# A recurrence and two MLPs on one core: the order of the first two units is changed

## The chip, the cores and the metric

One core of a Trainium2 chip runs the whole kernel. The metric is the device time of one launch in microseconds. Three runs of the kernel before took 1188.04, 1174.62 and 1179.17 us, median 1179.17. In the text all times are microseconds from the start of the profiled span unless they are marked ns.

## The reference

There are 4 batches, 8 heads, 768 tokens and 40 features of a head. For each batch and head a 40 x 40 state runs through the tokens, and the result is an input of two MLPs (320 -> 2048 -> 320 with leaky relu, then 320 -> 1536 -> 320 with a sigmoid gate).

```python
for t in range(S):
    y[:, :, t] = np.einsum('bhd,bhde->bhe', rt, state)
    Sa = np.einsum('bhde,bhe->bhd', state, at)
    state_decay = state * wt[:, :, None, :] - np.einsum('bhd,bhe->bhde', Sa, bt)
    state = state_decay + np.einsum('bhd,bhe->bhde', vt, kt)
h = x @ w_in;  x = np.maximum(0.01 * h, h) @ w_out
x = (1 / (1 + np.exp(-(x @ w_gate))) * (x @ w_val)) @ w_out2
```

## The kernel before, in words

**Chunks and units.** The recurrence is taken 64 tokens at a time. Such a piece is a chunk n (0 to 23), two chunks (2u and 2u+1) hold the two halves of a unit u (0 to 11) of the tokens' 128-blocks, and two units together give one block of x for the MLPs (blocks 0 to 5). In a chunk the features stand on the partitions of the lower and the upper half of the array, and eight groups q stand side by side, so each small step is 32 to 128 matmuls of 32 to 64 rows.

**Steps of a chunk** (names as in the code). `decay`: VectorE scans w to running products and their inverses. `a`, `b`, `k` are scaled by them, on VectorE at the start and on POOL from chunk 6 on (`pool_a`, `pool_b`, `pool_k`). `pe_a_ka` multiplies b with a, the products p (evicted by `act_a` into `p_sb`, stored to DRAM as `p_dram`), and k with a, ka (masked by `dve_ka`). p comes back in another layout as `p_unit` (`load_p`); from it VectorE computes the inverse T of a unit triangular matrix column by column (`inverse_columns`, two instructions for each of 31 columns, `t_unit`). T is stored (`store_t`) and loaded again in the products' layout (`load_t`, `t_sb`). `rhs`, `first`, `cross`, `ut_u` solve with T; `kb` turns k and b into token order (`kb_tok`); `st` forms the new state (`dve_st`), with the rows of v and u in `v_nu`; `vrur` gives v r and u r (masked by `dve_vrur`); `y` sums the output, `dve_y` scales it, and `store_y` stores it to x1.

**Order.** Each of the five engines runs a list written out by hand. SyncE's list is `sync_program`, and since an engine's list is in order, a wait at its head holds all that stands behind it. Its DMAs all go into one hardware queue. The first two units run in `tensor_start`, `scalar_start` and `vector_start`, before the MLPs, and there chunks 1 and 3 have tiles and banks of their own (`second_half`), in places that later hold weights: `spare_a` is under the third down weights (down 3), `spare_b` under down 2, `spare_c` under up 3, `spare_d` under down 1. From unit 2 (`START`) on there is a loop over units g and eight slots s, and the steps m of the first MLP (`up_products`, `down_products`; 16 for a block) are dealt to the slots by `STEPS` and `mlp_steps`. The PSUM banks of a step and the order in which steps take a bank are a table (`START_BANKS`, `START_ORDER`), from which every wait for a bank is counted.

**Weights.** Float32 weights and x are split into a high part (ScalarE, `split_hi`, `act_x`) and a low part (VectorE, `split_lo`, `dve_x`). There are 8 pieces (0: up 0, 1: down 0, 2: up 1, 3: up 2, 4: up 3, 5: down 1, 6: down 2, 7: down 3), loaded on POOL's queue into four stages, so piece 4 waits until piece 0 is split, and so on. `fill` issues products of the unit matrix whose result nobody reads.

**DMA waits that matter here.** `load_k` and `load_b` wait until the k,b products of the unit before are out. `load_late` (v, r, v_nu) waits for the y products of the unit before. `load_p` waits for all stores of p, and with it the T of units before. `load_x` waits until all four y of its block are stored. `act_t_unit` clears T for a later unit and waits until the one before is stored.

## Time and profile before

| | before |
|---|---|
| median of 3 runs | 1179.17 us |
| profiled execution, its time | 1177.58 us |
| profiled execution, its span | 1175.9 us |
| TensorE matmul busy | 1069.4 us (91%) |
| VectorE busy | 598.2 us (51%) |
| ScalarE busy | 396.8 us (34%) |
| POOL busy | 82.9 us (7%) |
| the chain that ended last | PE 75%, issue 12%, DVE 7% |
| mean granted TensorE clock | 0.939 |

A busy share of 91% is the mean of a start in which TensorE waits often and a long rest in which it hardly waits. So the page alone doesn't tell what a change of the first units is worth; the timelines of the first 300 us do. "PE" is a matmul record, "SPq" an issue by SyncE, "issue" a time in which an engine waited for nothing that the profile shows.

### The profile page before, as it was taken

Reading aid. Unit: us, or ns where it says so; the run is one execution under the profiler, and the core shown is the slowest. Engines: PE = TensorE matmul, PEld = TensorE weight load, DVE = VectorE, ACT = ScalarE, POOL = GpSimd, SP = SyncE. Lnnn points to the kernel's source line nnn. Section 1 sums busy time; section 2 is a strip of 40 time slices with the busy share of each in tenths; the row PEclk is TensorE's granted clock in tenths of the full one; section 3 lists DMA queues with packets and bytes.
Section 4 is the critical chain, followed back from the end, with each engine's and each line's share of the span. In section 5 each row is a group of like instructions: output and inputs, shape, how many; then the busy total and the mean of one; then the engine's idle time right before and its main releaser. Section 6 shows DMA issues by size and latency. Waiting matters only on the chain.

```text
span 1175.9 us, 35933 instructions
## 1 busy us (share of the span) xinstructions
PE 1069.4 (91%) x15838; PEld 912.9 (78%) x15838; DVE 598.2 (51%) x1323; ACT 396.8 (34%) x780; POOL 82.9 (7%) x84
## 2 busy tenths in 40 slices
PE   4686497877999999999999999999999999999998
PEld 4676376666778787877778787888888888888887
DVE  8863764656866776686756232443323232322322
ACT  2034242323534433354334334553322222222322
POOL 0001002020210102020200000000000000000000
PEclk8587697969999999999999999999999999999999
DMA  6557224345452543444251305230010102010000
GB/s 188 154 166 213 56 38 135 65 131 128 139 148 56 163 114 118 93 152 114 84 135 53 72 9 167 100 98 23 12 48 1 59 1 59 1 59 1 23 1 23
DMA packets 134986, 99.80 MB, mean 85 GB/s; under 512 B 96560, under 2 KB 111920, under 8 KB 134832
## 3 DMA queue, kind: packets, MB, share of 16 engines
q1 hardware_dynamic: 132384, 85.06, 26.7%
q0 software_dynamic: 2448, 12.45, 3.0%
q8 instruction: 125, 2.05, 0.7%
q14 instruction: 29, 0.24, 0.1%
HBM read 78.61 MB, written 18.87 MB: 83 GB/s over the span
## 4 chain that ended last, share of the span: by engine, by line
PE 75%; issue 12%; DVE 7%; ACT 2%; DMA 1%; SPq 1%; POOL 1%; ACTq 0%; DVEq 0%; POOLq 0%
PE pair_low L872 12%; PE pair L925 11%; PE pair_low L925 6%; PE bank L925 6%; PE bank L944 3%; PE bank L945 3%; PE bank L943 3%; DVE prod L1449 3%; PE pair_low L889 2%; DVE t_unit L1453 2%; PE bank L845 2%; PE bank L834 2%; PE bank L687 2%; PE pair_low L890 1%; PE pair_low L891 1%
## 5 line engine op out<-in xcount | busy, mean ns | idle before, releaser
L1499 DVE TENSOR_TENSOR g_lo<-g_full,g_hi 128x512 fp32r<-128x512 f32 x168 | 123.1, 733 | 233.1 <-ACT g_hi L1191 232.9
L1191 ACT CAST g_hi<-g_full 128x512 fp32r<-128x512 f32 x168 | 104.4, 621 | 134.7 <-DVE g_full L1551 131.6
L872 PE MATMUL pair_low<-x_hi,w_up 128*128 128x512 f32 x440 | 129.4, 426 | 19.5 <-issue 18.8
L1184 ACT ACTIVATE g_full<-pair_low 128x512 f32<-128x512 f32 x88 | 52.7, 599 | 221.0 <-PE pair_low L872 204.0
L872 PEld LDWEIGHTS pair_low<-x_hi,w_up 128*128 128x128 f32 x440 | 80.8, 196 | 38.8 <-issue 19.6
L1449 DVE TENSOR_TENSOR prod<-t_unit,p_unit 128x126 f32<-128x126 f32 (+22 forms) x341 | 96.9, 284 | 17.4 <-DMA p_unit<-p_dram 7.4
L1453 DVE TENSOR_TENSOR t_unit<-t_unit,prod 128x126 f32<-128x126 f32 (+22 forms) x341 | 93.6, 275 | 11.7
L1551 DVE TENSOR_TENSOR g_full<-pair,h_sb 128x512 f32<-128x512 f32 x36 | 24.9, 692 | 112.7 <-PE pair L925 112.0
L872 PE MATMUL pair_low<-x_lo,w_up 128*128 128x512 f32 x264 | 78.1, 406 | 0.0
L1551 DVE TENSOR_TENSOR g_full<-bank,h_sb 128x512 f32<-128x512 f32 x36 | 24.9, 692 | 94.6 <-PE bank L925 86.3
L925 PE MATMUL pair<-x_hi,up 128*128 128x512 f32 x240 | 62.8, 391 | 0.0
L872 PEld LDWEIGHTS pair_low<-x_lo,w_up 128*128 128x128 f32 x264 | 52.1, 197 | 12.0
L925 PEld LDWEIGHTS pair<-x_hi,up 128*128 128x128 f32 x240 | 44.1, 188 | 7.9
L399 POOL TENSOR_TENSOR k_sb<-k_sb,inv 128x512 f32<-128x512 f32 x20 | 25.1, 1258 | 340.3 <-DMA k_sb<-in_kF 326.1
L1256 ACT ACTIVATE h_sb<-pair_low 128x512 f32<-128x512 f32 x36 | 21.5, 598 | 75.2 <-PE pair_low L925 75.2
L889 PE MATMUL pair_low<-g_hi,w_dn 128*128 128x512 f32 x96 | 40.1, 417 | 7.1 <-DVE g_lo L1499 7.1
L944 PE MATMUL bank<-dn,g_hi 128*128 128x320 f32 x144 | 44.5, 309 | 0.0
L945 PE MATMUL bank<-dn,g_lo 128*128 128x320 f32 x144 | 44.5, 309 | 0.0
L943 PE MATMUL bank<-dn,g_hi 128*128 128x320 f32 x144 | 44.4, 309 | 0.0
L693 PE MATMUL bank<-a_sb,k_sb 40*64 40x64 f32 x704 | 29.7, 246 | 15.8 <-DVE k_sb L1437 8.5
L1256 ACT ACTIVATE h_sb<-pair 128x512 f32<-128x512 f32 x36 | 21.6, 599 | 56.6 <-PE pair L925 56.6
L925 PE MATMUL pair<-x_lo,up 128*128 128x512 f32 x144 | 40.4, 389 | 0.0
(244 smaller groups left out, 2565.1 us busy)
## 6 DMA issues: line engine op xcount, KB each, us to landing
b_sb<-in_bF SPq DMA_DIRECT2D x12, 512.0 KB, 5.3
a_sb<-in_aF SPq DMA_DIRECT2D x24, 256.0 KB, 5.4
k_sb<-in_kF SPq DMA_DIRECT2D x12, 512.0 KB, 3.9
v_sb<-in_vF SPq DMA_DIRECT2D x12, 512.0 KB, 6.1
r_sb<-in_rF SPq DMA_DIRECT2D x12, 512.0 KB, 8.0
p_unit<-p_dram SPq DMA_DIRECT2D x22, 256.0 KB, 4.2
w_raw<-in_wF SPq DMA_DIRECT2D x19, 260.0 KB, 3.9
stage<-in_w_out POOLq DMA_DIRECT2D x7, 640.0 KB, 6.1
```

What stands on the lines that cost most here:

```text
L872: last = nc.tensor.matmul(up_bank(m)[:], lhs, rhs, start=(e == 0), stop=(e == len(products) - 1))
L889: nc.tensor.matmul(bank[1 + kk][:], w_high, hi, start=(f == 0), stop=False)
L925: last = nc.tensor.matmul(o[:], lhs, rhs, start=(x == 0), stop=(x == len(products) - 1))
L943: nc.tensor.matmul(o, g_hi[:, par, tok], wt[:, 0, f % GT], start=(f == 0), stop=False)
L944: nc.tensor.matmul(o, g_hi[:, par, tok], wt[:, 1, f % GT], start=False, stop=False)
L945: last = nc.tensor.matmul(o, g_lo[:, par, tok], wt[:, 0, f % GT], start=False, stop=(f == NF2 - 1))
L1184: nc.scalar.activation(g_full[:], up_bank(m)[:], ACT.Lrelu).then_inc(g_ready, 1)
L1191: nc.scalar.copy(g_hi[:, m % 2], g_full[:]).then_inc(g_hi_ready, 1)
L1449: nc.vector.tensor_tensor(terms, target[:, 0:m, t:t + 1].to_broadcast([P, m, rest]), source[:, t, t + 1:C].unsqueeze(1).to_broadcast([P, m ...
L1453: nc.vector.tensor_tensor(target[:, 0:m, t + 1:C], target[:, 0:m, t + 1:C], terms, ALU.add).then_inc(column_ready, 1)
L1499: nc.vector.tensor_tensor(g_lo[:, m % 2], g_full[:], g_hi[:, m % 2].bitcast(F32), ALU.subtract).then_inc(g_lo_ready, 1)
L1551: nc.vector.tensor_tensor(g_full[:], bank[(5, 6)[m % 2]][:], h_sb[:, m % 2], ALU.mult).then_inc(g_ready, 1)
```

## The change

The products of `first` of unit 1 now follow right behind `rhs` of that unit. Behind them come `vrur` of unit 0, `cross` of unit 1, `y` of unit 0, and later `kb` of unit 1 and `a` of chunks 4 and 5. The k a products of chunks 4 and 5 move from the end of the start into step 1 of the MLP, the products of a for chunks 6 and 7 to steps 4 and 7, and step 7 of the MLP from slot 1 to slot 0 of unit 2. ScalarE's and VectorE's splits are spread over their lists, between the steps for which they wait. y of chunk 3 goes to `p_sb[:, 1]` instead of `spare_b`; it waits for the stores of p, the split of down 2 waits for 64 instead of 128 of y's stores, and `act_a` of chunk 7 waits for y 3's store. SyncE loads k and b for the next units (k 3 and b 4, k 4 and b 5, k 5 and b 6) ahead of the stores of T (of p of chunk 6 the first time) instead of at the start of the following unit. Fills are fewer in most places, and 30 stand at the end of the start.

```diff
         def y_of(n):
+            if n == 3:
+                return p_sb[:, 1]
@@ START_ORDER
-                       ("ut", 0), ("u", 0), ("ut", 1), ("u", 1), ("st", 0), ("st", 1), ("vrur", 0), ("vrur", 1),
-                       ("rhs", 2), ("rhs", 3), ("y", 0), ("y", 1), ("sn", 2), ("sn", 3),
-                       ("a", 4), ("a", 5), ("kb", 2), ("kb", 3),
-                       ("first", 2), ("first", 3), ("ut", 2), ("u", 2), ("ut", 3), ("u", 3), ("st", 2), ("st", 3),
-                       ("vrur", 2), ("vrur", 3), ("y", 2), ("y", 3), ("ka", 4), ("ka", 5), ("a", 6), ("kb", 4),
-                       ("kb", 5), ("a", 7)]
+                       ("ut", 0), ("u", 0), ("ut", 1), ("u", 1), ("st", 0), ("st", 1),
+                       ("rhs", 2), ("rhs", 3), ("first", 2), ("first", 3), ("vrur", 0), ("vrur", 1), ("y", 0), ("y", 1),
+                       ("sn", 2), ("sn", 3), ("ut", 2), ("u", 2), ("ut", 3), ("u", 3), ("kb", 2), ("kb", 3),
+                       ("st", 2), ("st", 3), ("a", 4), ("a", 5), ("vrur", 2), ("vrur", 3), ("y", 2), ("y", 3),
+                       ("ka", 4), ("ka", 5), ("kb", 4), ("kb", 5), ("a", 6), ("a", 7)]
-        STEPS = {(2, 0): [0, 1, 2, 3, 4, 5, 6], (2, 1): [7], (2, 2): [], (2, 3): [8], (2, 4): [], (2, 5): [9],
+        STEPS = {(2, 0): [0, 1, 2, 3, 4, 5, 6, 7], (2, 1): [], (2, 2): [], (2, 3): [8], (2, 4): [], (2, 5): [9],
@@ sync_program
-            load_w(sp, 6)
             store_y(sp, 0)
             store_y(sp, 1)
+            load_w(sp, 6)
...
             load_a(sp, 8)
+            load_k(sp, 3)
+            load_b(sp, 4)
             store_p(sp, 6)
...
             for g in range(START, NU):
                 n = 2 * g
-                load_k(sp, g + 1)
-                load_b(sp, g + 2)
+                if g > START + 2:
+                    load_k(sp, g + 1)
+                    load_b(sp, g + 2)
...
                 store_p(sp, n + 5)
+                if g < START + 2:
+                    load_k(sp, g + 2)
+                    load_b(sp, g + 3)
                 store_t(sp, g + 1)
@@ tensor_start
-            fill(pe, 18, "kb", 1)
+            fill(pe, 14, "kb", 1)
...
             pe_st(pe, 1)
-            pe_vrur(pe, 0)
-            pe_vrur(pe, 1)
-            fill(pe, 3, "ut", 0)
+            fill(pe, 4, "first", 0)
             pe_rhs_begin(pe, 2)
             pe_rhs_begin(pe, 3)
             pe_rhs_end(pe, 2)
             pe_rhs_end(pe, 3)
+            pe_first(pe, 2)
+            pe_first(pe, 3)
+            pe_vrur(pe, 0)
+            pe_vrur(pe, 1)
+            pe_cross(pe, 2)
+            pe_cross(pe, 3)
             pe_y_end(pe, 0)
             pe_y_end(pe, 1)
             pe_sn(pe, 2)
             pe_sn(pe, 3)
+            pe_ut_u(pe, 2)
+            pe_ut_u(pe, 3)
+            pe_kb(pe, 2)
+            pe_kb(pe, 3)
+            pe_st(pe, 2)
+            pe_st(pe, 3)
             pe_a_ka(pe, 4, None)
             pe_a_ka(pe, 5, None)
-            pe_kb(pe, 2)
-            pe_kb(pe, 3)
-            pe_first(pe, 2)
-            pe_first(pe, 3)
-            fill(pe, 2, "kb", 2)
-            pe_cross(pe, 2)
-            pe_cross(pe, 3)
-            fill(pe, 3, "kb", 2)
-            pe_ut_u(pe, 2)
-            pe_ut_u(pe, 3)
-            fill(pe, 3, "kb", 2)
-            pe_st(pe, 2)
-            pe_st(pe, 3)
             pe_vrur(pe, 2)
             pe_vrur(pe, 3)
-            fill(pe, 3, "ut", 2)
+            fill(pe, 2, "ut", 2)
...
             pe_y_end(pe, 3)
-            pe_a_ka(pe, None, 4)
-            pe_a_ka(pe, None, 5)
+            fill(pe, 30, "ut", 2)
@@ tensor_program
                         if (g, s, m) == (START, 0, 1):
-                            pe_a_ka(pe, 6, None)
+                            pe_a_ka(pe, None, 4)
+                            pe_a_ka(pe, None, 5)
...
-                        if (g, s, m) == (START, 0, 6):
-                            pe_a_ka(pe, 7, None)
+                        if (g, s, m) in ((START, 0, 4), (START, 0, 7)):
+                            pe_a_ka(pe, 6 + m // 7, None)
@@ act_a
+            if n == 7:
+                act.wait_ge(y_stored, 32 * 4)
@@ split_hi
             elif pieces[i] == ("down", 2):
                 act.wait_ge(t_stored, 64)
-                act.wait_ge(y_stored, 32 * 4)
+                act.wait_ge(y_stored, 32 * 2)
@@ scalar_start, behind act_t_unit(act, 2)
+            split_hi(act, 0)
+            split_hi(act, 1)
             act_rhs(act, 2)
             act_rhs(act, 3)
+            act_first(act, 2)
+            act_first(act, 3)
+            split_hi(act, 2)
+            act_cross(act, 2)
+            act_cross(act, 3)
+            split_hi(act, 3)
             act_sn(act, 2)
             act_sn(act, 3)
+            act_u(act, 2)
+            act_u(act, 3)
+            act_kb(act, 2)
+            act_kb(act, 3)
+            act_ut(act, 2)
+            act_ut(act, 3)
             act_a(act, 4)
             act_a(act, 5)
-            for i in range(4):
-                split_hi(act, i)
-            act_kb(act, 2)
-            act_kb(act, 3)
-            act_first(act, 2)
...
             for i in range(4, 8):
                 split_hi(act, i)
@@ scalar_program: act_a 6 moves from step 2 to 5, act_a 7 from step 6 to 7
@@ dve_y
+            if n == 3:
+                dve.wait_ge(p_stored, 128 * 3)
@@ vector_start
             dve_a(dve, 4)
+            split_lo(dve, 0)
+            split_lo(dve, 1)
+            dve_y(dve, 0)
+            dve_y(dve, 1)
             dve_decay(dve, 5)
             dve_b(dve, 5)
             dve_a(dve, 5)
-            dve_y(dve, 0)
-            dve_y(dve, 1)
-            for i in range(4):
-                split_lo(dve, i)
+            split_lo(dve, 2)
+            split_lo(dve, 3)
             dve_st(dve, 2)
             dve_st(dve, 3)
             dve_vrur(dve, 2)
             dve_vrur(dve, 3)
+            split_lo(dve, 4)
+            split_lo(dve, 5)
             dve_y(dve, 2)
             dve_y(dve, 3)
+            split_lo(dve, 6)
+            split_lo(dve, 7)
+            dve_decay(dve, 6)
             inverse_first(dve, 2)
-            for i in range(4, 8):
-                split_lo(dve, i)
-                inverse_columns(dve, 2, 2 * i - 8, 2 * i - 6)
-            dve_decay(dve, 6)
-            dve_ka(dve, 4)
-            dve_ka(dve, 5)
+            inverse_columns(dve, 2, 0, 8)
             dve_x(dve, 0)
@@ vector_first_steps
             dve_g_low(dve, 0)
-            inverse_columns(dve, 2, 12, 17)
+            dve_ka(dve, 4)
+            dve_ka(dve, 5)
+            inverse_columns(dve, 2, 12, 16)
...
             dve_g_low(dve, 5)
+            dve_g_low(dve, 6)
             dve_decay(dve, 8)
-            dve_g_low(dve, 6)
+            dve_g_low(dve, 7)
```

## Rows read from the trace of the kernel before

**Rows 1.** The page's head.
```profile
span 1175.9 us, 35933 instructions
```
**Rows 2.** Busy time in a stretch: PE, PEld, DVE, ACT, POOL, PEclk, DMA, GB/s.
```profile
125.60:141.00 15.40, 0.05 (x1) 0.08 (x1) 14.85 (x33) 5.36 (x6) 2.77 (x2) 0.56 0.30 87
```
**Rows 3.** Chain that ended last, 60 to 175: start, length, what.
```profile
95.03 2.34 PE bank L756 x64
...
133.01 1.67 ACT x_hi L1200 x3
...
140.95 3.70 PE pair_low L872 x8
...
167.29 1.81 PE pair_low L872 x8
```
**Rows 4.** Timeline of VectorE, 107 to 141: start, length, what [idle before].
```profile
107.88 0.49 DVE L1469 TENSOR_TENSOR u_first<-pair,st_sb 128x320 f32<-128x320 f32 x1 [10.23 <-PE pair L807]
...
114.02 1.28 DVE L1483 TENSOR_TENSOR spare_a<-bank,mask 128x512 f32<-128x512 f32 x2
...
137.88 2.97 DVE L1505 TENSOR_TENSOR x_lo<-x_f,x_hi 128x512 fp32r<-128x512 f32 x3
```
**Rows 5.** Waits from 125.6 to 141: total, times, longest.
```profile
ACT w_dn L1236 <- DMA x<-spare_b: 15.9, 1, 15.9
```
**Rows 6.** TensorE's waits from 172 to 302.
```profile
PE bank L687 <- POOL a_sb L385: 12.5, 3, 5.7
PE pair_low L889 <- DVE g_lo L1499: 3.3, 1, 3.3
```
**Rows 7.** Timeline of SyncE's issues, 83 to 138.
```profile
86.73 0.59 SPq L455 DMA_DIRECT2D w_raw<-in_wF  x1
...
102.84 1.54 SPq L521 DMA_DIRECT2D p_unit<-p_dram  x2
...
106.05 0.38 SPq L472 DMA_DIRECT2D b_sb<-in_bF  x1
...
126.53 0.94 SPq L557 DMA_DIRECT2D x_f<-x  x2
```
**Rows 8.** DMA issues from 83 to 94: count, KB each, us to landing.
```profile
w_raw<-in_wF SPq DMA_DIRECT2D x1, 260.0 KB, 6.4
```
**Rows 9.** TensorE's groups by form, 122.5 to 126: busy, mean ns.
```profile
L693 PE MATMUL pair<-a_sb,k_sb 40*64 40x64 f32 x64 | 2.5, 240 | 0.0
```
**Rows 10.** DMA issues from 224 to 240.
```profile
t_dram<-t_unit SPq DMA_DIRECT2D x2, 128.0 KB, 2.8
```
**Rows 11.** DMA issues from 102.5 to 110.
```profile
b_sb<-in_bF SPq DMA_DIRECT2D x1, 512.0 KB, 7.8
```
**Rows 12.** DMA issues from 126 to 132.
```profile
x_f<-x SPq DMA_DIRECT2D x2, 128.0 KB, 3.5
```
**Rows 13.** Chain that ended last, 172 to 196.
```profile
177.59 0.53 SPq L479
...
182.71 8.63 DMA w_raw<-in_wF
```
**Rows 14.** DMA issues from 41 to 56.
```profile
t_dram<-t_unit SPq DMA_DIRECT2D x2, 128.0 KB, 7.7
```
**Rows 15.** Timeline of SyncE's issues, 224 to 300.
```profile
275.24 1.28 SPq L530 DMA_DIRECT2D t_dram<-t_unit  x2
...
280.83 1.81 SPq L521 DMA_DIRECT2D p_unit<-p_dram  x2
...
289.79 1.38 SPq L479 DMA_DIRECT2D k_sb<-in_kF  x1
```
**Rows 16.** Timeline of VectorE, 274 to 304.
```profile
278.69 0.68 DVE L1493 TENSOR_TENSOR y_sb<-bank,decay 128x512 f32<-128x512 f32 x1
...
286.29 0.19 DVE L1449 TENSOR_TENSOR prod<-t_unit,p_unit 128x31 f32<-128x31 f32 x1 [6.91 <-DMA p_unit<-p_dram]
...
293.56 0.68 DVE L1499 TENSOR_TENSOR g_lo<-g_full,g_hi 128x512 fp32r<-128x512 f32 x1
```

More of the change, by code:

```diff
@@ L1313, in scalar_program @@
                         act_g(act, m)
-                        if (g, s, m) == (START, 0, 2):
-                            act_a(act, 6)
                         if (g, s, m) == (START, 0, 3):
```

17 lines of the change are left out of this document (6 added, 11 removed).

## The prediction

> **What bounds the kernel now.** Read in this order: the page's head, the sums by stretch, the chain of waits, the waits by engine, the two timelines (SyncE and VectorE), and last the DMA answers. The profiled execution has a span of 1175.9 us [rows 1] and took 1177.58 us; the median of the three runs is 1179.17, 1.6 above it. My sum is made against 1177.58. A measurement of this kernel can tell about 1% (12 us) from no change.
>
> From about 302 us on TensorE is dense and at full clock, and the diff touches nothing there. So only the place of two points counts: the first up product (140.95), and the point at about 302 from which TensorE never waits for long.
>
> Ahead of the first point TensorE does nothing for 15.4 us, while VectorE is busy 14.85 of 15.40 [rows 2]. The reader is to see that this is one VectorE queue: the splits of weights 4 to 7, decay 6, eight inverse columns, two k a masks, the three x_lo, ending at 140.85, and the product starts 0.1 later [rows 3, 4]. The queue begins at 123.9, behind y of chunk 3. ScalarE stood 15.9 us at the split of down 2 until that y was stored [rows 5], but VectorE's own splits stood behind that y too, so this wait alone is worth nothing; it counts only together with the new order.
>
> Between 172 and 302 TensorE waits 12.5 us for the scaled a of POOL (5.7, 5.7 and the rest 1.1), and once 3.3 for g_lo [rows 6].
>
> **Start: the first up product.** Four fills fewer ahead of the first products of unit 0 help a little and are not counted. The vrur products of unit 0 and the first and cross products change places. On the way to y of chunk 1, whose end starts the late loads of unit 1 (v, r, v_nu), the first and cross products now come ahead. 64 such products took 2.34 at half clock [rows 3], so some 1.3 at full, twice: the loads start 2.6 later. In the old trace they are through when the w load behind them lands, 86.73 + 6.4 = 93.1 [rows 7, 8]; so v_nu is there by 95.7 with no more traffic than before. But w_split now rises early, and the loads of stages 4 and 5 (1.4 MB, POOL's queue) run beside it. I take 97.5, bounds 95.7 and 101.
>
> The state products need v_nu. From them to the end of the vrur masks the old trace needs 115.3 - 107.9 = 7.4 and 0.9 for the product itself [rows 4]; a of chunks 4 and 5 now stands between, 64 products at about 2.5 [rows 9] and one ScalarE copy. That makes 97.5 + 8.3 + 2.9 = 108.7. Behind it comes the VectorE queue of before: 123.9 to 140.85, 17.0, less two k a masks and plus two y, each pair 1.3 as the pair of masks at 114.02 [rows 4]: 125.7. Splits 4 and 5 now cover the wait for the y products, which is most of the gain.
>
> The other way to x: a of chunk 5 is evicted at about 105 (97.5, 128 products and two copies), and with issues and a landing like T's 2.8 [rows 10] p of unit 2 is stored about 108.5. The load of p_unit, then a, v_tok, k and b follow; in the old trace that took 102.84 to 106.05 + 7.8 = 113.9, so 11.0 [rows 7, 11]. The y stores, issued at 113, now stand behind these on SyncE's queue: 119.5. Reading back takes 126.53 to 128.2 + 3.5, 5.2 [rows 7, 12]; then 1.67 for x_hi and 1.0 for the last of the three x_lo [rows 3, 4], and 1.0 for the stores: 128.4. This is the later one. One issue gap as TensorE has them in this stretch adds about 1. **129.5 instead of 140.95: -11.5**; bounds 124 (no queueing, -17) and 135 (v_nu at 101, and a gap of 3, -6). The new wait of y of chunk 3 for p_stored costs nothing if the p stores land by 111; behind it in VectorE's queue stand two splits, and the act of chunk 7's p waits for its store, long done by then. The 30 fills end before 128 and cost nothing; the 8 us after the y products are still empty, so I expect the first product at half clock as now, 3.70 instead of 1.81 [rows 3]; if the fills hold the clock, 1.8 less.
>
> Here the Trainium skill can be set against the rows. The old trace shows SyncE's loads by themselves, never beside two stage loads. "DMA: Bandwidth & Descriptors", section "Queues, rings and completion order", says that an engine with work from several queues takes them in turn, packet by packet. By that rule SyncE's 1.34 MB get half of the 210 GB/s of rows 13, 12.7 us, v_nu is ready at 99.3, and the sum would be 1.8 higher than mine. No row of before has both in flight.
>
> **First steps, to state products of unit 2.** One more step is ahead of the a of chunk 7: eight up products at 1.81 and eight down products of the same size, 3.6 [rows 3]. The k a products of chunks 4 and 5, free before in the idle stretch, now stand among the steps: 2.5 [rows 9]. Act of p 7, its stores, the load of p_unit, the late loads and w of chunk 9 keep their order; decay 9 started when that w landed, 191.34, and the state followed it. From 177.59 to there 2.9 MB went by [rows 13]; k and b (1.05 MB) are now gone from them, by share 4.7 with their issues. Sum **+1.4**, bounds -1 and +4. The 5.7 of POOL's wait is thus no gain here: the w load covers it.
>
> **k 4 and b 5 ahead of the store of T 3.** The second 5.7 goes: k now comes ahead of T's load, p_unit, w and y. In VectorE's program the last columns of unit 3 stand behind y of chunk 5, so its k,b products are done before T, and SyncE waits for nothing. But T's store stands behind 1 MB. T landed 2.8 after issue alone [rows 10] and 7.7 behind a row of loads [rows 14]: between 0 and 4.9 later. I take 1.9, since half of the megabyte has gone when T is issued. TensorE waits for this T, so **-3.8**, bounds -5.7 and -0.8.
>
> **k 5 and b 6 ahead of the store of T 4.** Here the order is the other way: all columns of unit 4 are done before y of chunk 7. The loads wait for the k,b products of chunk 9, and these for the bank that y 7 empties: 279.4 + 1.2 (64 small products at full clock, as above) = 280.6, and T, ready at 275.24 [rows 15, 16], is held 5.4, with two issues 6.4, with the queue as above 8.3. Queued behind it on SyncE: T's load, p_unit of unit 5 (280.83), w, y 7, x of block 1. VectorE already stands 6.91 for that p_unit, and its 26 column instructions are ahead of the g_lo at 293.56 for which TensorE waits 3.3 [rows 6, 15, 16]. So the 3.3 become 11.6. Saved is the last 1.1 of POOL's wait (k came with an issue at 289.79 [rows 15]). 8.3 - 1.1 = 7.2; the longer stop leaves the products behind it at half clock, 0.8 (bounds 0 and 4). **+8.0**, bounds +5 and +14. Up product 16 needs x of block 1, also 8 late, but this fits under the same stop.
>
> From unit 5 on the loads stand where they stood: 0.
>
> **Sum**: -11.5 + 1.4 - 3.8 + 8.0 = -5.9; 1177.6 - 5.9 = 1171.7, say **1172**.
>
> **Rivals.**
> A. *The start gains all it can.* No queueing of x or v_nu: 124 to 125. T 4 costs only its wait, +6. Then -16 + 1.4 - 3.8 + 6 = -12.4: 1165. For it: in the old trace the splits and x_lo have no dependence but the queue. Against: the y stores meet k and b.
> B. *Slower: T 4 held at SyncE.* Place: store of T 4. Price: 5.4 + 1.0 + the full 4.9 behind the megabyte, less 1.1, and 4 for half clock: 14.2; T 3 by the same queue only -0.8. Sum -11.5 + 1.4 - 0.8 + 14.2 = +3.3: 1181. It decides from a price of 14 on when the start gains 11.5, from 8 on when it gains 6 (rival C).
> The rule on the same page and section of the Trainium skill, that each DMA engine takes one queue's descriptors in ring order, speaks for B; rows 14 agree (7.7 against 2.8).
> C. *The start moves little.* v_nu at 101, an issue gap of 3, x behind the loads: 135, -6 + 1.4 - 3.8 + 8 = -0.4: 1177. The change then only trades one wait for the other.
> D. *No cost at T 4*: VectorE has slack in its columns after all; -11.5 + 1.4 - 5.7 - 1.1 = -17: 1161. Against it stands the row of 6.91.
>
> **Chances.** Forecast (1168 to 1176) 0.42; A 0.24; D 0.08; C 0.14; B 0.12. Some of the forecast's lower end is faster by over 1% (below 1167.4 against the median 1179.17), hardly any; over 1191 only B with C together. Faster 0.34, within 1% 0.60, slower 0.06. Range: A and C inside, half of B and D out: 1160 to 1181; the likeliest case's own range is 1168 to 1176.
>
> **What would show it.** First up product at 124 to 135; in the waits up to it, x_lo waiting for x_hi (x read back late) means the DMA way was the later one. Start of the late loads of unit 1 at about 86. The wait for scaled a gone at all three places. Store of T 3 landing over 4 after issue; store of T 4 issued after the k,b products of chunk 9; VectorE's wait for p_unit of unit 5 near 15 instead of 6.91, TensorE's for g_lo near 11. Wrong would be: T 4 issued before k 5, or a first product later than 135.

## The result: 0.8% slower, 1187.5 us against 1179.2

The changed kernel takes 1187.49 us (median of 14 runs, 1182.74 to 1193.39), the kernel before 1179.15 beside it; the ratio is 1.008, 95% interval [1.005, 1.011]. The forecast was 1172. The profiled execution took 1192.23 us with a span of 1190.5, 14.6 us longer than the profiled one of before, where the medians differ by 8.3: single executions scatter by 5 us and more to either side, so the traces say where the time lies and the medians how much it is. One of the 14 executions of the kernel before took 2389.13 us; such slow ones are not among those that the ratio compares.

First lines of the page of the changed kernel, with the row of one DMA queue (packets, MB, share):

```profile
span 1190.5 us, 36003 instructions
...
PE 1081.6 (91%) x15874; PEld 925.3 (78%) x15874; DVE 591.5 (50%) x1323; ACT 396.8 (33%) x780; POOL 83.2 (7%) x84
...
q8 instruction: 126, 2.06, 0.7%
```

The last row I had read past in the page of before (125 packets there). It becomes the key to TensorE's gaps: 15874 products by 126 packets are 126 products to a packet of 16 KB.

These times (us from the span's start) are read from the two traces:

| point | before | after | forecast |
|---|---|---|---|
| late loads of unit 1 issued | 83.7 | 91.1 | 86 |
| v_nu of unit 1 there | 92.7 | 102.6 | 97.5 |
| state products of unit 1 start | 107.0 | 102.8 | 97.5 |
| v r masks of chunk 3 end | 115.3 | 114.8 | 108.7 |
| y of chunk 3 ends | 123.9 | 122.2 | |
| first up product | 140.95 | 137.12 | 129.5 |
| from there to VectorE's state of unit 2 | 53.2 | 63.9 | +1.4 |
| end of inverse 3 to scaled a of chunk 10 | 17.6 | 14.3 | -3.8 |
| end of inverse 4 to up product 16 | 26.6 | 34.5 | +8.0 |

**The start.** The chain of waits from 60 to 140 (start, length, what), where before [rows 3] had VectorE's queue:

```profile
83.04 1.65 issue
...
87.87 3.19 PE bank L852 x64
...
92.65 9.99 DMA v_nu<-in_vN
...
114.52 3.57 PE bank L841 x64
118.09 3.43 PE bank L852 x64
...
122.58 5.12 DMA x<-p_sb
...
129.35 4.25 DMA x_f<-x
133.63 1.67 ACT x_hi L1206 x3
135.29 1.83 issue
137.12 2.90 PE pair_low L879 x6
```

The reader is to see three things: v_nu takes 10 us to come, the y products of unit 1 (lines 841 and 852) run at half clock, 7.0 us for 128 (7.2 in the kernel before), and y stored and x read back take 5.1 and 4.3. TensorE's longest gap doesn't stand in this chain, since the wait for v_nu lies over it. Its row in TensorE's timeline:

```profile
99.35 0.32 PE L715 MATMUL bank<-ident,b_sb 40*64 40x40 f32 x1 [4.43 <-issue]
```

It falls in the middle of the k,b products, between two that wait for nothing. And the stretch in front of the first up product, as [rows 2] (busy time of PE, PEld, DVE, ACT, POOL, then PEclk, DMA, GB/s):

```profile
121.50:137.10 15.60, 6.89 (x60) 6.71 (x61) 14.94 (x29) 4.20 (x5) 6.25 (x4) 0.82 0.57 178
```

VectorE is as full as before; the fills ended at 128.4 and TensorE then stands 8.7 us, so the first up products still run at half clock (the eight take 3.75).

**The first steps.** SyncE's issues from 140 to 200:

```profile
170.29 1.80 SPq L513 DMA_DIRECT2D p_dram<-p_sb  x4
172.19 1.27 SPq L531 DMA_DIRECT2D t_dram<-t_unit  x2
176.85 1.90 SPq L542 DMA_DIRECT2D t_sb<-t_dram  x4
178.80 0.49 SPq L456 DMA_DIRECT2D w_raw<-in_wF  x1
179.33 1.92 SPq L513 DMA_DIRECT2D p_dram<-p_sb  x4
184.50 1.12 SPq L522 DMA_DIRECT2D p_unit<-p_dram  x2
```

The store of p of chunk 6 stands at 170.29 (before 154.86), since its products now come in step 4 and its eviction in step 5. Behind this store in SyncE's list stands T of unit 2, ready at 163.5 and issued at 172.2, then its load, then w of chunk 8, which VectorE waits for (its waits from 60 to 320: total, times, longest):

```profile
DVE restart L1411 <- DMA w_raw<-in_wF: 16.2, 2, 8.5
DVE prod L1457 <- DMA p_unit<-p_dram: 16.0, 1, 16.0
```

**T 3 and T 4.** SyncE's issues from 232 to 306:

```profile
232.87 0.35 SPq L480 DMA_DIRECT2D k_sb<-in_kF  x1
...
233.80 1.28 SPq L531 DMA_DIRECT2D t_dram<-t_unit  x2
239.39 1.92 SPq L542 DMA_DIRECT2D t_sb<-t_dram  x4
...
286.18 0.35 SPq L480 DMA_DIRECT2D k_sb<-in_kF  x1
...
287.80 1.55 SPq L531 DMA_DIRECT2D t_dram<-t_unit  x2
293.57 1.93 SPq L542 DMA_DIRECT2D t_sb<-t_dram  x4
```

Inverse 3 ends at 233.78: T 3 isn't held and only lands later (5.6 after its issue, before 3.5). Inverse 4 ends at 280.64: T 4 is held 7.2 behind k and b. VectorE pays for it at p_unit, 15.96 instead of 6.91 [rows 16], and TensorE at g_lo, 4.7 instead of 3.3. TensorE's waits from 60 to 320:

```profile
PE pair L726 <- ACT kb_tok L1137: 11.0, 2, 5.9
PE pair_low L879 <- issue: 8.7, 1, 8.7
PE pair_low L896 <- DVE g_lo L1509: 6.5, 2, 4.7
PE pair L814 <- DMA v_nu<-in_vN: 6.2, 2, 5.5
...
PE bank L694 <- POOL a_sb L386: 4.4, 1, 4.4
```

Of the 12.5 for the scaled a [rows 6] 4.4 are left, and in place of the rest stand waits for v_nu and for kb_tok.

### The profile page after: what moved, and what is told of

It is laid out like the page before. It is cut to its first block, busy times and chain, and to the rows that moved or that the text cites. A ratio compares the mean times of both kernels' runs of the same rounds, so it can differ in the third digit from the quotient of the medians.

```text
span 1190.5 us, 36003 instructions
## 1 busy us (share of the span) xinstructions
PE 1081.6 (91%) x15874; PEld 925.3 (78%) x15874; DVE 591.5 (50%) x1323; ACT 396.8 (33%) x780; POOL 83.2 (7%) x84
## 4 chain that ended last, share of the span: by engine, by line
PE 81%; DMA 6%; DVE 5%; issue 4%; ACT 2%; SPq 2%; ACTq 0%; DVEq 0%
PE pair_low L879 13%; PE pair L932 11%; PE pair_low L932 6%; PE bank L932 5%; PE bank L952 3%; PE bank L951 3%; PE bank L950 3%; PE bank L852 2%; PE bank L827 2%; PE pair_low L896 2%; DVE t_unit L1461 2%; DVE prod L1457 2%; PE bank L841 2%; PE bank L694 2%; DMA v_nu<-in_vN 2%
## 5 line engine op out<-in xcount | busy, mean ns | idle before, releaser
L1457 DVE TENSOR_TENSOR prod<-t_unit,p_unit 128x126 f32<-128x126 f32 (+22 forms) x341 | 91.1, 267 | 27.0 <-DMA p_unit<-p_dram 16.9
L1461 DVE TENSOR_TENSOR t_unit<-t_unit,prod 128x126 f32<-128x126 f32 (+22 forms) x341 | 96.9, 284 | 11.7
L726 PEld LDWEIGHTS pair<-st_sb,a_sb 40*64 40x64 f32 x704 | 26.7, 146 | 20.0 <-ACT kb_tok L1137 11.8
L726 PE MATMUL pair<-st_sb,a_sb 40*64 40x40 f32 x704 | 31.3, 237 | 11.9 <-ACT kb_tok L1137 11.0
```

Of the source, the lines that this page charges most:

```text
L726: return nc.tensor.matmul(rhs_place(n, q)[half(i)], a_sb[half(i, D), n % 5, q], st_sb[half(i, D), n % 2, q], start=(q == TQ // 2), stop=la ...
L1457: nc.vector.tensor_tensor(terms, target[:, 0:m, t:t + 1].to_broadcast([P, m, rest]), source[:, t, t + 1:C].unsqueeze(1).to_broadcast([P, m ...
L1461: nc.vector.tensor_tensor(target[:, 0:m, t + 1:C], target[:, 0:m, t + 1:C], terms, ALU.add).then_inc(column_ready, 1)
```

## The experiments

Fifteen kernels. Times are medians, ratios against the kernel before beside them on the same chip.

| kernel | median | ratio, 95% interval |
|---|---|---|
| after | 1187.5 | 1.008 [1.005, 1.011] |
| e1 all k,b loads in their old places | 1189.9 | 1.010 [1.005, 1.015] |
| e2 k 5, b 6 in their old place | 1181.5 | 1.005 [1.002, 1.008] |
| e3 a of chunk 6 evicted early | 1186.6 | 1.009 [1.005, 1.013] |
| e4 before, k,b early | 1177.7 | 1.000 [0.997, 1.003] |
| e5 = e2 and e3 | 1180.5 | 1.002 [0.998, 1.005] |
| e6 = e5, y of unit 0 first | 1179.8 | 0.999 [0.996, 1.002] |
| e7 = e5, x ahead of k 2, b 3 | 1179.1 | 1.001 [0.998, 1.004] |
| e8 = e5, stage loads behind v_nu | 1179.6 | 1.000 [0.998, 1.003] |
| e9 before, k 3 to b 5 early | 1168.7 | 0.994 [0.992, 0.997] |
| e10 = e8 without 38 fills | 1168.0 | 0.994 [0.991, 0.997] |
| e11 before, splits alone | 1175.4 | 0.998 [0.995, 1.001] |
| e12 = e8, w of chunk 6 later | 1176.4 | 0.999 [0.997, 1.001] |
| e13 before without 42 fills | 1182.2 | 1.004 [1.002, 1.007] |
| e14 = e9, splits, without 42 fills | 1175.5 | 0.998 [0.995, 1.000] |
| e15 after without 38 fills | 1181.3 | 1.002 [1.000, 1.004] |

### The loads of k and b

**e1**, on the changed kernel:

```diff
-            load_k(sp, 3)
-            load_b(sp, 4)
             store_p(sp, 6)
...
-                if g > START + 2:
-                    load_k(sp, g + 1)
-                    load_b(sp, g + 2)
+                load_k(sp, g + 1)
+                load_b(sp, g + 2)
...
-                if g < START + 2:
-                    load_k(sp, g + 2)
-                    load_b(sp, g + 3)
```

> The changed kernel with the loads of k and b of units 3 to 6 back in their old places in SyncE's list; everything else of the change stays. Theory Q (SyncE's in-order list): T 4 is issued within 0.2 us of its last column again (7.2 in the changed kernel), VectorE's wait for p_unit of unit 5 falls from 16.0 to about 7, TensorE's for g_lo from 4.7 to about 3; the waits for POOL's scaled a come back (5.7 and 1.1). Net: 9 back at T 4, 3.3 lost at T 3, 1 lost in the first steps: 4 to 6 faster than the changed kernel, about 1183. Rival C (the loss is clock and issue gaps behind the new order of the start): no more than 2 faster, 1186 or more.

My theory had forecast 4 to 6 us faster than the changed kernel, and that was a miss. T 4 is issued at 288.00, at once behind inverse 4 (287.97), but no time is gained: TensorE's wait for the scaled a is 17.9 us in all, with one of 10.6, and inverse 3 ends at 238.3 instead of 233.8. So what the early loads save at T 3 and what they cost at T 4 weigh about the same, and the whole change isn't slow because of them.

**e2**, only the last of the three pairs back (`if g > START + 1`, `if g < START + 1`):

> The changed kernel with only k of unit 5 and b of unit 6 loaded at the old place, so T 4's store has nothing ahead of it; k 3, b 4, k 4, b 5 stay early. Theory Q: only the hold at T 4 goes, the 3.3 at T 3 stay: 7 to 9 faster than the changed kernel, about 1180, and about 3 faster than the kernel with all loads in the old places. Rival: if the queue behind loads (a landing later by 2) and not the wait for the k,b products of chunk 9 (5.4) is what costs at T 4, T 3 costs as much as it gains and this kernel equals the one with all loads in old places.

Measured 1181.5: 6.0 less than the changed kernel by the medians, 3.5 by the ratios (1.005 against 1.008), so the sign is as expected and the size smaller than the 7 to 9 forecast. T 4 is issued at 274.42 behind inverse 4's end at 274.39, and up product 16 is at 304.0 instead of 315.2.

**e4**, the early loads alone on the kernel before:

> The kernel before with nothing but the early loads of k and b. Theory Q: gains 3.3 at T 3 and up to 1.3 in the first steps, loses 8 at T 4: 2 to 5 slower than the kernel before, about 1182. Rival (early loads are good, the changed start spoils them): 5 or more faster than the kernel before, since its 12.5 us of waits for POOL's a go.

No difference, 1177.7, where I had expected 2 to 5 slower. The trace shows that this is a sum of two. SyncE's issues from 262 to 290:

```profile
273.41 0.35 SPq L479 DMA_DIRECT2D k_sb<-in_kF  x1
...
274.83 1.54 SPq L530 DMA_DIRECT2D t_dram<-t_unit  x2
```

Inverse 3 had ended 6.7 us earlier than before (219.8 for 226.55; 1.7 of them were there at the first up product already, 139.3 for 140.95, ahead of anything that the edit touches), and inverse 4 ended at 267.88, 7.3 earlier, but its T was held to 274.83, and up product 16 came at 303.2 (before 301.85).

**e9** keeps the first two pairs early and leaves k 5, b 6 behind T 4:

```diff
             load_a(sp, 8)
+            load_k(sp, 3)
+            load_b(sp, 4)
             store_p(sp, 6)
...
-                load_k(sp, g + 1)
-                load_b(sp, g + 2)
+                if g > START + 1:
+                    load_k(sp, g + 1)
+                    load_b(sp, g + 2)
...
+                if g < START + 1:
+                    load_k(sp, g + 2)
+                    load_b(sp, g + 3)
                 store_t(sp, g + 1)
```

> The kernel before with k and b of two places alone moved ahead of the T stores (k 3 with b 4, k 4 with b 5); k 5 and b 6 stay behind T 4. With k 5 early as well, the same kernel had gained 6.7 us at the end of inverse 3 (219.82 for 226.55) and then lost it again, 6.9 us, at the store of T 4. My theory, that the hold of T 4 is a cost of k 5 and b 6 alone: the 6.7 us stay, less the last 1.1 us of the wait for scaled a; T 4 is issued within 0.1 us of inverse 4's end, up product 16 starts at about 296 and the median is some 5 to 6 us below before's, ratio 0.995. Rival, that VectorE's columns and the loads of unit 5 set that point anyway: up product 16 at 300 to 302 and no difference.

1168.66, ratio 0.9942 [0.9919, 0.9965]: it beats both kernels. SyncE's timeline from 262 to 290:

```profile
266.55 1.28 SPq L530 DMA_DIRECT2D t_dram<-t_unit  x2
271.61 2.75 SPq L541 DMA_DIRECT2D t_sb<-t_dram  x4
...
283.42 0.55 SPq L479 DMA_DIRECT2D k_sb<-in_kF  x1
```

T 4 goes out 0.03 after inverse 4 (266.52), up product 16 starts at 295.3, 6.6 earlier than before (1.9 of them from the first up product, at 139.1). TensorE still waits, from 172 to 302:

```profile
PE pair_low L895 <- DVE g_lo L1505: 6.7, 1, 6.7
PE pair L813 <- DMA v_nu<-in_vN: 6.2, 2, 3.9
```

The 12.5 for the scaled a have become 6.2 for v_nu and 3.4 more for g_lo: half of what the wait seemed to be worth.

### The first steps

**e3**, on the changed kernel (with ScalarE's eviction in step 2 instead of 5 and the bank order to match):

```diff
                             pe_a_ka(pe, None, 5)
+                            pe_a_ka(pe, 6, None)
...
-                        if (g, s, m) in ((START, 0, 4), (START, 0, 7)):
-                            pe_a_ka(pe, 6 + m // 7, None)
+                        if (g, s, m) == (START, 0, 7):
+                            pe_a_ka(pe, 7, None)
```

> The changed kernel with the a products of chunk 6 back in step 1 (behind the k a products) and their eviction in step 2; step 7 stays in slot 0. Theory Q: store of p 6, T 2's store and load and the load of w 8 are issued long before p 7 and no longer stand ahead of it, so from the first up product to the state products of unit 2 it takes 55 to 58 us instead of 63.9 (53.2 in the kernel before): 5 to 8 faster than the changed kernel, about 1181. Rival D (the late loads of unit 2 are slow by themselves, whatever stands ahead of them): still 62 or more, 1186 to 1188.

From the first up product to VectorE's state 56.4 us, as expected (63.9 after, 53.2 before). SyncE's timeline from 140 to 200:

```profile
156.60 2.02 SPq L513 DMA_DIRECT2D p_dram<-p_sb  x4
161.71 1.26 SPq L531 DMA_DIRECT2D t_dram<-t_unit  x2
```

T of unit 2 is out at 161.7 instead of 172.2. In the median nothing sure of it arrives (1186.6, ratio 1.009), where I had expected about 1181: the hold of T 4 is still there, 7.1.

**e5** takes both cures.

> The changed kernel with both cures: a of chunk 6 in step 1 and its eviction in step 2, and k 5, b 6 at their old place. Theory Q says that the two losses stand one behind the other and add: up product 16 starts near 300 (315.2 in the changed kernel, 301.9 before), 11 to 13 faster than the changed kernel, 1175 to 1177, so within 0.3% of the kernel before. If the two cures overlap (one hides the other's loss), 1181 or more.

1180.5, ratio 1.002: 7 us better than the changed kernel, 3.5 to 5.5 more than I expected. So these two steps together are the loss against before (by the ratios e2 alone gives back 0.3 of the 0.8%, e3 alone nothing); but the rest of the change, its start and two pairs of early loads (which alone give e9's 0.9942), is worth nothing together. I took that as pointing to the start, but the traces of e5 and e9 say otherwise:

| point | e9 | e5 | e5 against e9 |
|---|---|---|---|
| first up product | 139.1 | 134.6 | -4.5 |
| VectorE's state of unit 2 | 192.0 | 191.2 | -0.9 |
| end of inverse 3 | 221.0 | 223.8 | +2.8 |
| end of inverse 4 | 266.5 | 271.2 | +4.7 |
| up product 16 | 295.3 | 300.4 | +5.1 |

The start of e5 is ahead, and it loses behind it: 3.6 us in the first steps, 3.7 up to inverse 3 and 1.9 up to inverse 4. In these last two stretches stand two gaps of TensorE in the middle of a group of equal products, which e9 doesn't have at 0.5 us or more. e5's timeline of TensorE, 204 to 207 and 242 to 245:

```profile
205.61 0.25 PE L800 MATMUL pair<-rhs_sb,t_sb 64*64 64x40 f32 x1 [2.85 <-issue]
...
243.29 0.33 PE L800 MATMUL pair<-rhs_sb,t_sb 64*64 64x40 f32 x2 [2.04 <-issue]
```

They belong to the gaps of the section on the grid below.

### The start

How far single executions scatter is to be known first. The changed kernel, e1, e2, e3 and e5 have the same lists up to the first up product, and it starts at 137.1, 137.4, 136.9, 136.9 and 134.6; before, e4 and e9 are equal up to there too, with 140.95, 139.3 and 139.1. So a difference of under 3 us between two traces at this point shows nothing by itself.

Three kernels each take one suspect out of e5.

**e6**, v r, u r and y of unit 0 ahead of the first products of unit 1:

```diff
             pe_st(pe, 0)
             pe_st(pe, 1)
-            fill(pe, 4, "first", 0)
+            pe_vrur(pe, 0)
+            pe_vrur(pe, 1)
+            fill(pe, 3, "ut", 0)
             pe_rhs_begin(pe, 2)
...
+            pe_y_end(pe, 0)
+            pe_y_end(pe, 1)
             pe_first(pe, 2)
```

> The kernel with both cures, and in the start the v r products and y of unit 0 back ahead of the first products of unit 1 (TensorE: v r, right sides, y, first, cross); splits, kb, a and the rest of the order stay as changed. Theory L (late loads): the start gains only 3.8 because y of chunk 1 ends 7.4 later and v, r, v_nu of unit 1 are loaded behind it. Then v_nu lands near 94 instead of 102, the masks of chunk 3 end near 107 and the first up product starts at 129 to 131: 6 to 8 faster than the kernel with both cures, 1169. Rival X (the reading back of x behind k and b sets the start): the first product comes no more than 3 earlier.

The late loads go out at 84.4 and v_nu is there at 95.2, but the state products start at 103.7 and the first up product at 136.95. The theory that late loads set the start falls. The chain of waits from 80 to 106 shows what stands there instead:

```profile
87.09 2.38 issue
...
93.84 2.11 issue
...
99.60 2.30 issue
```

**e7**, the loads of k 2 and b 3 behind x:

```diff
-            load_k(sp, 2)
-            load_b(sp, 3)
             store_y(sp, 2)
             store_y(sp, 3)
             load_x(sp, 0)
+            load_k(sp, 2)
+            load_b(sp, 3)
```

> The kernel with both cures, with y 2 and 3 stored and x of block 0 read back ahead of the loads of k 2 and b 3 in SyncE's list. Rival X: x lands at 129.5 to 130.5 instead of 132 to 133.6, and the first up product starts 2 to 3 earlier, as far as VectorE's list allows; k 2 then lands near 137, and POOL's scaling of it may hold the k a products of step 1 by 1 to 3. Theory L: 0 to 2 faster than the kernel with both cures in the whole.

First up product at 132.8, 1.8 earlier than e5's 134.6, and no difference in the median. The stretch that the edit touches is 2.3 shorter (19.7 from the end of chunk 3's masks to the first product, 22.0 in e5), so the reading back of x is part of the wait, as rival X says, but within the scatter.

**e8**, the stage loads of pieces 4 to 7 held back:

```diff
                 pool.wait_ge(w_split, i - 3)
+                pool.wait_ge(v_nu_loaded, 64)
```

> The kernel with both cures, where POOL's loads of weight pieces 4 to 7 also wait until v_nu of unit 1 is in. If packets of the two queues take turns on the DMA engines, v_nu of unit 1 lands 9.0 to 9.5 after the first of the late loads (11.4 now, 9.0 in the kernel before), the first up product starts about 2 earlier. If they don't disturb each other, it stays at 11.4. The pieces themselves land by 111, in time for their splits.

v_nu lands 6.6 us after the first late load is issued, against 11.2 in e5, which differs in this edit alone. Over all the kernels these loads take 10.8 to 11.9 with stage loads in flight (eight kernels) and 6.6 to 9.0 without (nine), so the stage loads cost 2 to 5 us. But the state products start at 101.8, as in e5: TensorE comes to them no earlier, and the first up product, at 138.5, is not earlier than e5's either but 3.9 later. TensorE's gap in the k,b products:

```profile
99.05 0.33 PE L716 MATMUL bank<-ident,b_sb 40*64 40x40 f32 x1 [4.03 <-issue]
```

**A grid.** Ahead of which of TensorE's products, counted from the first of the program, are there gaps of over 0.3 us in the stretch from 60 to 126, and how long are they?

```
product        724   850  1101  1227  1353  1479  1605  1730  1854
before               3.4         0.6         3.4         1.1   2.9
after                4.1   0.4   1.6               4.4   1.0
e1             1.6   4.4   1.2                     4.1   0.7
e4                   2.6         0.9   0.5   1.6               2.4
e5                   3.8   1.1                     3.8
e6             2.9   1.2         1.0   2.4   2.1   2.3   0.4
e8                   3.8   0.9   1.3               4.0   3.3
```

The order of the products differs, but the gaps are at the same numbers, 124 to 126 apart or twice that: as many products as one packet of the instruction queue holds. (Left out are gaps ahead of a step's first product, which waits for another engine or a load: 588, 1512, 1698, 1981.) So I formed theory G: TensorE comes to the end of the instructions it has and waits for the next packet.

The kept traces have the packets' own times, and they bear it out. DMA of the changed kernel, 96 to 98.2, in its gap from 94.9 to 99.35:

```profile
q8 instruction: 1, 0.02, 2.8%
```

This packet is through at 97.8, and TensorE goes on 1.5 us later. The seventeen traces have 71 gaps of over 1.4 us on the grid between 60 and 300 us (ahead of a step's first product not counted). In every one of them one such packet ends, 1.2 to 1.7 us before TensorE goes on.

**e10** takes away products ahead of the gaps, on e8:

```diff
-            fill(pe, 24)
...
-            fill(pe, 14, "kb", 1)
```

> On the kernel with the stage loads held back (k 5 in its old place, a of chunk 6 early): the 24 fills at the very start and the 14 ahead of the first products of unit 0 are left out, that is 76 of TensorE's products, 1605 - 76 of which lay ahead of its longest issue gap. Theory G, the gaps lie on a grid in TensorE's instruction stream (in ten kernels they are at products 724, 850, 1101, 1227, 1353, 1479, 1605, 1730, steps of 125 to 126, whatever stands there): the gap stays at product 1605, now 111 products into the k,b products instead of 35, and is shorter, 2.4 instead of 4.0, since TensorE comes to it 1.6 later; state products of unit 1 start at 99 to 100 instead of 101.8, and the first up product up to 2 us earlier than 138.5, unless the lower clock without fills takes it back. Rival W, the gap belongs to the work that stands there: it stays 35 products into the k,b products, and the state products stay at 101 to 102.

TensorE's timeline from 93 to 100.6:

```profile
95.38 0.33 PE L798 MATMUL pair_low<-t_sb,spare_a 64*40 64x64 f32 x2 [2.90 <-issue]
...
99.66 0.22 PE L716 MATMUL bank<-ident,b_sb 40*64 40x40 f32 x1 [0.63 <-issue]
```

The gaps are at products 1478 and 1604, the second 110 products into the k,b products where it was 35: the place in the stream decides, not the work. State products at 100.3, first up product at 135.1 (138.5 in e8, but 134.6 in e5, which has the fills). By the ratios it is 7.8 us faster than e8, more than the 3.4 of the start: behind the start, from up product 16 (300.1) to the end, its trace takes 864.5 us against 874 to 877 in before, after and e8, without the two short stretches at half clock that each of these has there. Why it does is open.

**e12**, w of chunk 6 behind the load of p_unit, on e8:

```diff
-            load_w(sp, 6)
             store_p(sp, 4)
             store_p(sp, 5)
             load_p(sp, 2)
+            load_w(sp, 6)
```

> On the kernel with the stage loads held back until v_nu is there: the load of w of chunk 6 (0.79 MB), which SyncE issues right behind the late loads of unit 1, stands behind the load of p_unit of unit 2. Theory F, TensorE's next instructions come in by the same DMA engines and wait among the loads: with neither stage loads nor w in flight ahead of product 1605 the gap of 4.0 us there falls to 2 or less, and the state products of unit 1 start at 98 to 99.8 instead of 101.8. Rival, the gap does not depend on the traffic: it stays at 4 and the state products at 101.5 to 102. Elsewhere w of chunk 6 lands some us later, which decay 6 does not need before 126; the time within 2 us of the same kernel without this edit.

```profile
97.88 0.25 PE L716 MATMUL bank<-ident,b_sb 40*64 40x40 f32 x1 [3.30 <-issue]
```

The gap is 3.3 for 4.0, the state products start at 100.35, and there is no gap at product 1730 (3.3 in e8). That lies between theory and rival and shows neither: e8 itself, with the stage loads away, has no shorter gap at 1605 than e5 (4.0 against 3.8), and e5, with all the loads in flight, has no gap at product 1730 either. v, r, v_nu and the y stores were in flight in all of them.

**e11**, the splits alone, on the kernel before (with y of chunk 3 in the other tile and its two waits):

```diff
             dve_vrur(dve, 3)
+            split_lo(dve, 4)
+            split_lo(dve, 5)
             dve_y(dve, 2)
             dve_y(dve, 3)
-            inverse_first(dve, 2)
-            for i in range(4, 8):
-                split_lo(dve, i)
-                inverse_columns(dve, 2, 2 * i - 8, 2 * i - 6)
+            split_lo(dve, 6)
+            split_lo(dve, 7)
             dve_decay(dve, 6)
+            inverse_first(dve, 2)
+            inverse_columns(dve, 2, 0, 8)
```

> One part of the change alone on the kernel before: y of chunk 3 in the other tile with its two waits, and VectorE's splits 4 to 7 around y of chunks 2 and 3, ahead of the inverse columns; the order of all products, of SyncE's list and of ScalarE as before. Theory S, all that the change gained at its start comes from these splits and the new order of the products brought nothing: y of chunk 3 still ends at 123.9, splits 4 and 5 (3.5 us) are out of the queue behind it, first up product at 137.4 (before 140.95, after 137.12), the time 2 to 4 us below before's, ratio 0.997 to 0.998. Rival O, the order of the products was needed for it: first up product at 139.5 or later.

First up product at 134.1: 6.9 earlier than before, 3.0 earlier than with the whole change. Its chain from 114 to 140, and below it the same products in the chain of the kernel before:

```profile
114.86 1.92 PE bank L836 x64
116.78 1.94 PE bank L847 x64
118.74 0.70 DVE p_sb L1499
```

```profile
116.03 3.57 PE bank L834 x64
119.60 3.60 PE bank L845 x64
```

The 128 y products take 3.9 us at full clock here, and 7.2 and 7.0 at half clock in before and after. So the 6.9 us have to be taken apart:

| stretch | before | e11 | after |
|---|---|---|---|
| v r masks of chunk 3 end | 115.3 | 114.5 | 114.8 |
| from there to the end of y of chunk 3 | 8.6 | 4.9 | 7.4 |
| from there to the first up product | 17.0 | 14.7 | 14.9 |

Only the last row has the moved splits in it: 2.4 us. It is 17.0 in all four kernels with the old list of VectorE (before, e4, e9, e13) and 14.7 in both with the splits alone moved (e11, e14). The other 4.5 us lie ahead: e11's gap at product 1854 was 1.4 instead of 2.9, and the granted clock stayed at 2.4 GHz until 124.0 where it fell to 1.2 GHz at 113.7 in before. The splits can't have done that, since they stand behind it on another engine; I take it for the scatter of single executions (4.9 against 7.1 and 7.9 for the same stretch in e4 and e9). So theory S holds, with 2.4 instead of 3.5 us for the splits; the 3.0 us to the changed kernel are the clock of the y products, and the new order of the products shows neither a gain nor a cost at this point (masks at 114.8 against 115.3 and 114.5). Of the 6.9 us 2.6 are left at up product 16, and the median is 2.2 lower: no certain difference.

**e13, e14, e15** ask whether fills and gaps cost the kernel before as well, and whether the gains add up. e13 is before without `fill(pe, 24)` and `fill(pe, 18, "kb", 1)`; e14 has these two out, and the edits of e9 and e11; e15 is the changed kernel with the two fills of e10 out.

> The kernel before without its 24 fills at the very start and without the 18 ahead of the first products of unit 0: 84 of TensorE's products fewer, nothing else changed. Theory G2, the fills are a cost of their own, since TensorE's instructions run out at fixed product numbers and every fill brings the work behind it nearer to the next one: gaps stay at products 850, 1227, 1479, 1730 (within 2) and the time is 4 to 8 us below before's, ratio 0.993 to 0.997. Rival K, on the kernel before the fills do their work (the clock of the first products), and the 7.8 us that their removal brought on the kernel with the stage loads held back came from that kernel's own order: no difference, ratio 0.999 to 1.002.

> The kernel before with three things: k 3, b 4, k 4, b 5 ahead of the stores of T 2 and T 3 (alone: 0.9942), the splits around y of chunks 2 and 3 with y of chunk 3 in the other tile (alone: 0.998), and the 42 fills of the start left out. If they add up: 6.8 + 2.4 + 4 to 8, so 1160 to 1164, ratio 0.985 to 0.989, first up product at 132 to 134 and up product 16 at 291 to 294. If they share one bound behind the start (VectorE's columns or g_lo, the loads of unit 5), as the splits alone already lost 4.2 of their 6.9 us between the first and the sixteenth up product: up product 16 at 295 or later and 1165 to 1168.

> The changed kernel without its 24 fills at the very start and without the 14 ahead of the first products of unit 0 (76 products fewer), nothing else changed. State products of unit 1 wait for v_nu (102.64) there, so by the grid alone they move little: 101 to 102.5, first up product at 135 to 136.5. If the fills cost 8 us on their own, as on the kernel with the stage loads held back, 1179 to 1181, ratio to before 1.000 to 1.002; if the changed kernel's own waits (v_nu, T 4) cover them, 1185 to 1188, ratio 1.006 to 1.009.

e13 is slower, 1.004 [1.002, 1.007], so theory G2 (the fills are a cost wherever they stand) falls. Its first up product is 3.4 earlier (137.5), but up product 16 is 4.2 later (306.05). e15 is 6 to 7 us faster than the changed kernel (1.002 against 1.008; first up product 133.2, up product 16 at 309.6 for 315.2, T 4 still held 6.8). e14 doesn't reach e9 alone (0.998 against 0.994): its first up product is at 140.7, with a wait of 3.6 ahead of the first products of unit 1 (for kb_tok) and a gap of 3.1 at product 1854, in the v r products. That is not a failure to add up: the three ratios alone, 0.994, 0.998 and e13's 1.004, multiply to 0.9965, and e14's interval is 0.995 to 1.000. What failed is the gain that I had put for the fills. The fills-out edit has no sign of its own.

Part of it can be read from the grid behind the start, between 200 and 270 us. The nine kernels with the changed order and all fills have gaps at products 3241 and 3870, of 1.3 to 3.1 and 0.9 to 3.2 us; in e10 and e15, the two with the changed order and without the fills, these are gone, and one of 2.2 and 2.4 stands at 4246. Before, e4, e9 and e11 have at most 1.3 at 3239 and 0.7 at 3867, but e13 has 2.4 at 3112 and 1.7 at 3616, and e14 has 4.0 at 3741. So where the grid falls is worth some us either way.

## Why the prediction was wrong, step by step

1. **Start, -11.5 forecast, -3.8 measured: mis-sized by 7.7.** Three parts of the step failed; (a) and (b), ahead of the masks of chunk 3 (108.7 forecast, 114.8 measured), have 6.1 of the 7.7. (a) v_nu at 97.5: it came at 102.6, because y of unit 0 came 5 later than priced (gaps of 0.4 and 1.6, products at half clock). (b) "The state products need v_nu" and one gap of about 1: with v_nu at 97.4 (e8) or 95.2 (e6) they still start at 101.8 and 103.7. TensorE's own way through its small products, with 6 to 8 us of gaps between 78 and 103, is as long as that of v_nu. (c) VectorE's queue behind the masks, 17.0: it measured 22.3 (114.8 to 137.1), since the y products ran at half clock and VectorE waited 2.7 for them, and decay 6 took 4.3 beside POOL's work where it takes 2.9 in e11. Sum for VectorE's way: 125.7 + 6.1 + 5.3 = 137.1, where the first product was. I gave the gain to splits and order together; by e11 the splits give 2.4 of it, and the order had brought the masks only 0.5 forward instead of 6.6. What I had read rightly is that the wait ahead of the first product is one VectorE queue, and that x comes late behind k 2, b 3 (y stored 5.1 and x read 4.3 after; e7 gets 1.8 of it).

On the v_nu load I had set the Trainium skill, "DMA: Bandwidth & Descriptors", section "Queues, rings and completion order", with its turns packet by packet between queues, against my own 11.2. The estimate by that rule was 12.7 us. Measured are 11.6 in the changed kernel and 10.8 to 11.9 in all eight with stage loads in flight, so my figure was the nearer one; that the loads share with the stage loads, as the rule has it, agrees (6.6 without them in e8).

2. **First steps, +1.4 forecast, +10.6 measured: the step that failed most.** "Act of p 7, its stores, the load of p_unit, the late loads and w of chunk 9 keep their order": true, but I followed only chunk 7. The eviction of a of chunk 6, which had stood in step 2, moved to step 5, and T of unit 2 and w of chunk 8 stand behind its store on SyncE. e3 undoes just that: -7.5 of the 9.2 that I missed, in the trace; in the median it counts only together with e2's edit (e5). The price of k and b by their share of the bytes (4.7) was wrong as well: the stretch from the last p store to the next w took 13.7 instead of 15.0, 1.3 less for 1.05 MB.

3. **T 3, -3.8 forecast, -3.3 measured** (17.6 to 14.3), with the landing 2.0 later (forecast 1.9). Right.

4. **T 4, +8.0 forecast, +7.9 measured** (26.6 to 34.5): held 7.2 (6.4 with the issues), VectorE's wait 16.0 (near 15), TensorE's for g_lo. Right in mechanism and size, and e2 takes 6.0 us off by undoing it (3.5 by the ratios); but TensorE's wait for g_lo is only 4.7, where I said 11: 5.9 of the price show as a wait for kb_tok.

5. **The sum.** The four steps are -3.8 + 10.6 - 3.3 + 7.9 = 11.4 in the traces, and 3.2 us are spread (0.4 ahead of inverse 3's end, 1.5 up to inverse 4's, 1.3 behind up product 16). The profiled pair lies 6.3 further apart than the medians. Of the rivals, B was nearest in size (1181) and had one cause (T 4, priced at 14.2 where 7.9 was measured), C the start: both together, with the first steps that none of them had, are what happened.

**Open.** Why a grid shifted by 76 to 84 products changes the time behind 300 us, and with what sign. That the gaps are waits for instruction packets is shown by their places, the packets' count and times, and e10; that loads in flight lengthen them is not shown (e8 and e12 don't settle it), and a kernel with no loads in flight there was not tried. What the new order of the products costs or gains in the median is not known either: no kernel has e9's loads and e11's splits with all fills and the old order, to be set beside e5. The clock at the first up products, with fills up to them, was not tried.

## What to carry to other kernels

A list written out by hand has to be followed item by item when a step moves: the eviction that slid by three steps, not the one that seemed to matter, set the next store, T and w behind it. A transfer may go ahead of another on an in-order queue only if what it waits for is done by then: the same edit was 6.7 us ahead at the end of inverse 3 and lost them at T 4, and leaving the last pair out (e9) gave the fastest version of before. Test the parts of a reordering one by one, and then compare the traces stretch by stretch: of the 6.9 us that moving the splits alone seemed to gain, 4.5 stood ahead of the splits.

## What the runs showed of the hardware

- The queue of instructions moves packets of 16 KB, one for each 126 of TensorE's products. In stretches of small products (64 of them in 1.3 us at full clock) TensorE stands 0.4 to 4.6 us at the packet's end, at the same product numbers in all these kernels (the table above; 4.6 in e3). When fills are left out ahead, the gaps keep their numbers and other work stands at them (e10). TensorE goes on 1.2 to 1.7 us after the next packet is in (71 gaps in seventeen traces).
- In the longest of these gaps in the changed kernel (94.9 to 99.35) the granted clock fell from 2.4 to 1.2 GHz, at 97.3, and stayed there until 121.2; so the 128 y products took 7.0 us, against 3.9 at full clock in e11. In the kernel before it fell at 113.7, behind a gap of 2.9 us, and they took 7.2.
- Stage loads on POOL's queue beside SyncE's late loads made these longer: 10.8 to 11.9 us in eight kernels, 6.6 to 9.0 in the nine without them in flight (11.2 against 6.6 in e5 and e8).
- A T store of 256 KB took 5.6 to 6.4 us from issue to landing behind k and b of 1 MB (T 3 5.6 and T 4 5.8 in the changed kernel, T 4 6.4 in e4). Without them it took 3.5 (T 2 to T 4 of before), at T 4 up to 5.0 (e9).
